# Router logits as native float32 matmuls with the tokens as stationary operand

## The chip, the cores and the metric

The kernel runs on one NeuronCore of a Trainium2 chip. The metric is device time in microseconds (us) of one execution. TensorE (PE in the rows, PEld for its weight loads), VectorE (DVE), ScalarE (ACT) and GpSimd (POOL) compute; SyncE (SP), ACT and POOL issue DMAs. TensorE's clock is granted at one of two levels here, 2.4 GHz (1.00 in the rows) or 1.2 GHz (0.50).

## The reference, cut to what matters

```python
x = attention(q, k, v)            # 4 batches, 8 heads, 576 tokens of 64: local and strided masks
                                  # -> x of [2304, 512]
do_compute = x @ w_skip > 0
logits = x[do_compute] @ w_gate   # [*, 8]
e_idx = argmax(logits, 1)
gate_w = softmax(logits)[e_idx]
y[e_idx == e] = gate_w * (relu(xc @ w1[e]) @ w2[e])     # 8 experts, 512 -> 1024 -> 512
x[do_compute] = xc + y
out = leaky_relu(x @ w_in, 0.01) @ w_out                # 512 -> 2048 -> 512
```

All of it is float32. The change touches `x @ w_skip` and `x @ w_gate`, nine columns together.

## The kernel before

Four stages follow one another, and almost nothing of one stage overlaps the next, since each needs all of the one before.

**Attention** (to 153.6 us in the profile): four batches with eleven groups of queries each. Line 1249 transposes q and k in chunks, L1262 and L1271 make the scores, L1283 transposes the probabilities, L1296 multiplies them with v: four heads in each group, a float32 product for each head. Its first chunks of q and k go from PSUM to SBUF on ScalarE (L750). Ahead of these copies ScalarE's program has one step of the router: it waits for the nine columns of router weights, `wg`, and rounds them to the high part of `wgs` (L800). VectorE makes the low part (L945).

**Router logits** (L1355 to L1388). There are 18 tiles of 128 tokens. `x_sb` has tokens on partitions, so each tile takes four PE transposes (L1369) into a PSUM bank, `XRT`. ScalarE copies the bank, rounded to float32r, to `xrh` (L819); VectorE subtracts that from the bank and leaves the rest in `xrl` (L1030). Two tiles make a round of 256 tokens. For each of the four chunks of 128 features TensorE runs two float32r matmuls (L1386), with the 18 columns of `wgs` (nine high, nine low) stationary and the 256 tokens of `xrh`, then of `xrl`, moving. The result has 18 partitions and 256 columns. ScalarE copies it to `lt` (L826), TensorE turns it back with two small transposes (L1376) into `LOG`, with tokens on partitions, and VectorE adds the two halves at the end (L1048, L1049). The turns back of a round stand two rounds behind its matmuls in TensorE's program.

**Router plan** (L1050 to L1125): some forty small VectorE steps, with two bursts of matmuls between (L1393, L1395: ranks; L1404: token lists), then gathers of tokens by GpSimd. **Experts** (L1431, L1445): float32, eight tiles of 160 tokens in this run. **MLP** (L1518, L1535): float32r in high and low parts.

The engines run their programs in order and meet at semaphores only. The last piece of `x_sb` is loaded by SyncE (L423, L425) after the last store of attention; tile 13 is the first that needs it. SyncE's program at the start issues q and k of batch 0, loads of v, then q and k of batch 1, and more loads of v; ScalarE takes its part of the second q (L795) between two groups of batch 0.

Of the kernel before, what the change touches and what calls it, by code (L numbers as in the profile page):

```python
# [5 lines left out]
F32 = mybir.dt.float32  # L6
F32R = mybir.dt.float32r
# [15 lines left out]
def attention_experts_mlp(nc, q, k, v, w_skip, w_gate, w1, w2, w_in, w_out, out):  # L23
# [66 lines left out]
    wg = at(keep, "wg", [P, KD, E + 1])  # L90
    wgs = at(keep, "wgs", [P, KD, 2 * (E + 1)], F32R)
    ZC = 20
# [32 lines left out]
    r = [region_a]  # L125
    xrh = at(r, "xrh", [P, 2, KD, 2 * P], F32R)
    xrl = at(r, "xrl", [P, 2, KD, 2 * P], F32R)
    lt = at(r, "lt", [2 * (E + 1), 2, 2 * P])
    ls = at(r, "ls", [P, NT, E + 1])
    lmax = at(r, "lmax", [P, NT])  # L130
# [65 lines left out]
    with ExitStack() as ctx:  # L196
# [3 lines left out]
        def sem(name):  # L200
            return ctx.enter_context(nc.semaphore(name))
# [28 lines left out]
        s_rt = sem("s_rt")  # L230
        s_wgh = sem("s_wgh")
        s_wgl = sem("s_wgl")
        s_rhi = sem("s_rhi")
        s_rlo = sem("s_rlo")
        s_lg = sem("s_lg")
        s_lt = sem("s_lt")
        s_bk = sem("s_bk")
        s_r = sem("s_r")
# [49 lines left out]
        OP = [bank[i][:, 0:4 * (DH + 1)].rearrange("m (h d) -> m h d", h=4) for i in (6, 7)]  # L288
        LW = 2 * (E + 1)
        XRT = [bank[i] for i in (0, 1, 6, 7)]  # L290
        LGT = [bank[i][0:LW, 0:2 * P] for i in (4, 5)]
        LOG = bank[2][:, 0:NT * LW].rearrange("p (t e) -> p t e", e=LW)
        NR = NT // 2
# [448 lines left out]
        def _(act):  # L742
# [55 lines left out]

            act.wait_ge(s_wg, 32)
            act.activation(wgs[:, :, 0:E + 1], wg[:, :, :], ACT.Copy).then_inc(s_wgh, 1)  # L800
            act.wait_ge(s_vz, 3)
# [10 lines left out]

            for i in range(NR + 2):
                for t in (2 * i, 2 * i + 1):
                    if t < NT:
                        act.wait_ge(s_rt, t + 1)
                        if i >= 2:
                            act.wait_ge(s_lg, i - 1)
                        act.activation(xrh[:, i % 2, :, (t % 2) * P:(t % 2 + 1) * P],  # L819
                                       XRT[t % 4].rearrange("d (c t) -> d c t", c=KD),  # L820
                                       ACT.Copy).then_inc(s_rhi, 1)
                if i >= 2:
                    act.wait_ge(s_lg, i - 1)
                    if i >= 4:
                        act.wait_ge(s_bk, i - 3)
                    act.activation(lt[:, i % 2, :], LGT[i % 2], ACT.Copy).then_inc(s_lt, 1)  # L826
            act.wait_ge(s_r, R_SHIFTED)
# [103 lines left out]
        def _(dve):  # L931
# [4 lines left out]
            for hs in range(2):  # L936
# [4 lines left out]
                if hs == 0:  # L941
                    dve.memset(kt[:, :, 2:4, :], 0.0).then_inc(s_vz, 1)
            dve.wait_ge(s_vz, 4)
            dve.wait_ge(s_wgh, 1)
            dve.tensor_tensor(wgs[:, :, E + 1:LW], wg[:, :, :], wgs[:, :, 0:E + 1].bitcast(F32),  # L945
                              ALU.subtract).then_inc(s_wgl, 1)

# [78 lines left out]

            for t in range(NT):
                dve.wait_ge(s_rhi, t + 1)
                w_ = slice((t % 2) * P, (t % 2 + 1) * P)
                dve.tensor_tensor(xrl[:, t // 2 % 2, :, w_],  # L1030
                                  XRT[t % 4].rearrange("d (c t) -> d c t", c=KD),
                                  xrh[:, t // 2 % 2, :, w_].bitcast(F32), ALU.subtract
                                  ).then_inc(s_rlo, 1)
            n_ = [0]

            def step(ins):
                n_[0] += 1
                ins.then_inc(s_r, 1)
                dve.wait_ge(s_r, n_[0])

            def free(ap, shape, axis):
                return ap.unsqueeze(axis).to_broadcast(shape)
# [9 lines left out]
            dve.tensor_tensor(sh[:, :, :], ls[:, :, 0:E], free(lmax[:, :], T3, 2), ALU.subtract  # L1052
                              ).then_inc(s_r, 1)
            n_[0] += 1
            assert n_[0] == R_SHIFTED
            step(dve.tensor_tensor(eq[:, :, :], ls[:, :, 0:E], free(lmax[:, :], T3, 2), ALU.is_equal))
            step(dve.tensor_tensor(eq[:, :, :], eq[:, :, :], free(c_pref[:, :], T3, 1), ALU.mult))
            dve.tensor_scalar(takes[:, :], ls[:, :, E], 0.0, None, ALU.is_gt).then_inc(s_r, 1)
            n_[0] += 1
# [171 lines left out]
        def _(pe):  # L1231
# [125 lines left out]

            pe.wait_ge(s_wgl, 1)
            for i in range(NR + 3):
                for t in (2 * i, 2 * i + 1):  # L1360
                    if t >= NT:
                        continue
                    for b in range(B):
                        if t == b * S // P:
                            pe.wait_ge(s_x[b], 32)
                    if t >= 4:
                        pe.wait_ge(s_rlo, t - 3)
                    for c in range(KD):
                        last = pe.transpose(XRT[t % 4][:, c * P:(c + 1) * P],  # L1369
                                            x_sb[:, t, c * P:(c + 1) * P], ident[:, :])  # L1370
                    last.then_inc(s_rt, 1)
                j = i - 3
                if j >= 0:
                    pe.wait_ge(s_lt, j + 1)
                    for u in range(2):
                        last = pe.transpose(LOG[:, 2 * j + u, :], lt[:, j % 2, u * P:(u + 1) * P],  # L1376
                                            ident[0:LW, 0:LW])
                    last.then_inc(s_bk, 1)
                j = i - 1
                if 0 <= j < NR:  # L1380
                    pe.wait_ge(s_rlo, 2 * j + 2)
                    if j >= 2:
                        pe.wait_ge(s_lt, j - 1)
                    for c in range(KD):
                        for n, xp in enumerate((xrh, xrl)):
                            last = pe.matmul(LGT[j % 2], wgs[:, c, :], xp[:, j % 2, c, :],  # L1386
                                             start=(c == 0 and n == 0), stop=(c == KD - 1 and n == 1))
                    last.then_inc(s_lg, 1)  # L1388

# [171 lines left out]
POOL_ALL = 27  # L1561
R_SHIFTED = 5
R_ONEHOT = 11
R_HALVES = 32
R_HOTS0 = 33
R_HOTS = 35

# [24 lines left out]
```

## Time and profile before

| | us |
|---|---|
| median of 3 runs | 782.5 |
| the runs | 781.97, 782.5, 1056.55 |
| profiled execution, its own time | 783.94 |
| its span, first to last instruction | 781.7 |
| TensorE busy | 720.1 (92%) |
| VectorE, ScalarE, GpSimd busy | 275.3, 261.9, 125.2 |
| mean granted TensorE clock | 0.967 |

Busy times are sums over the whole span, and stages differ: what a step is worth is read from the chain of waits, which follows the last instruction back to what released it. Where TensorE is busy in the router its instructions are small, and what matters is how far apart their starts are, not the length that the profile gives one of them, since neighbours overlap.

### The profile page before, as it was taken

Reading aid. Unit: us, or ns where it says so; the run is one execution under the profiler, and the core shown is the slowest. Engines: PE = TensorE matmul, PEld = TensorE weight load, DVE = VectorE, ACT = ScalarE, POOL = GpSimd, SP = SyncE. Lnnn points to the kernel's source line nnn. Section 1 sums busy time; section 2 is a strip of 40 time slices with the busy share of each in tenths; the row PEclk is TensorE's granted clock in tenths of the full one; section 3 lists DMA queues with packets and bytes.
Section 4 is the critical chain, followed back from the end, with each engine's and each line's share of the span. In section 5 each row is a group of like instructions: output and inputs, shape, how many; then the busy total and the mean of one; then the engine's idle time right before and its main releaser. Section 6 shows DMA issues by size and latency. Waiting matters only on the chain.

```text
span 781.7 us, 12704 instructions
## 1 busy us (share of the span) xinstructions
PE 720.1 (92%) x4627; PEld 667.3 (85%) x4627; DVE 275.3 (35%) x569; ACT 261.9 (33%) x521; POOL 125.2 (16%) x116
## 2 busy tenths in 40 slices
PE   2989999792999999994999999999999999999997
PEld 2888888771999999993898999999899998989986
DVE  4667567656000001002233232323323232332222
ACT  4687687351111112211223222322322232232222
POOL 2120100002855554403001000100100010000000
PEclk9999899895899999996999999999999999999999
DMA  8583756784799998924001200120120012001001
GB/s 174 115 182 97 183 127 168 239 284 151 266 313 314 317 317 307 303 91 136 3 1 40 82 1 1 41 81 1 42 80 0 0 40 80 0 0 41 1 0 41
DMA packets 74072, 91.05 MB, mean 116 GB/s; under 512 B 25745, under 2 KB 46737, under 8 KB 74034
## 3 DMA queue, kind: packets, MB, share of 16 engines
q1 hardware_dynamic: 68210, 74.46, 31.5%
q0 software_dynamic: 4768, 16.06, 6.4%
q8 instruction: 24, 0.39, 0.2%
q10 hardware_dynamic: 1056, 0.02, 0.1%
q14 instruction: 14, 0.11, 0.0%
HBM read 73.88 MB, written 16.65 MB: 116 GB/s over the span
## 4 chain that ended last, share of the span: by engine, by line
PE 82%; ACT 6%; DVE 4%; DMA 4%; issue 3%; ACTq 0%; POOL 0%; DVEq 0%; POOLq 0%; SPq 0%
PE psum L1518 26%; PE psum L1535 25%; PE psum L1431 9%; PE psum L1445 9%; ACT kt L750 4%; PE psum L1271 3%; PE psum L1296 2%; DMA wg<-in_moe_w_skip_dram 1%; PE psum L1249 1%; PE psum L1369 1%; DMA x_rows<-xo 1%; PE psum L1502 1%; PE psum L1386 1%; PE psum L1455 1%; PE psum L1283 1%
## 5 line engine op out<-in xcount | busy, mean ns | idle before, releaser
L1518 PE MATMUL psum<-x2h,wih 128*128 128x384 f32 x384 | 131.4, 342 | 1.4 <-DVE x2l L1191 1.4
L1209 DVE SCALAR_TENSOR_TENSOR g_act<-g_raw 128x384 f32<-128x384 f32 x96 | 53.6, 559 | 220.8 <-ACT g_raw L911 220.4
L1518 PE MATMUL psum<-x2h,wil 128*128 128x384 f32 x384 | 130.1, 339 | 0.0
L1518 PE MATMUL psum<-x2l,wih 128*128 128x384 f32 x384 | 129.7, 338 | 0.0
L911 ACT ACTIVATE g_raw<-psum 128x384 f32<-128x384 f32 x96 | 47.2, 492 | 236.6 <-PE psum L1518 236.6
L1535 PE MATMUL psum<-woh,g_l 128*128 128x512 f32 x288 | 114.0, 396 | 0.0
L1535 PE MATMUL psum<-wol,g_h 128*128 128x512 f32 x288 | 113.7, 395 | 0.0
L1535 PE MATMUL psum<-woh,g_h 128*128 128x512 f32 x288 | 112.2, 389 | 0.5 <-DVE g_l L1213 0.5
L1431 PE MATMUL psum<-xt,wring 128*128 128x160 f32 x512 | 81.6, 307 | 0.6 <-issue 0.6
L1445 PE MATMUL psum<-hp,wring 128*128 128x160 f32 x512 | 77.4, 299 | 0.0
L1518 PEld LDWEIGHTS psum<-x2h,wih 128*128 128x128 f32 x384 | 72.7, 189 | 5.4 <-DVE x2l L1191 1.8
L1518 PEld LDWEIGHTS psum<-x2l,wih 128*128 128x128 f32 x384 | 72.7, 189 | 3.4
L1431 PEld LDWEIGHTS psum<-xt,wring 128*128 128x128 f32 x512 | 74.8, 196 | 0.8 <-issue 0.8
L1213 DVE TENSOR_TENSOR g_l<-g_act,g_h 128x384 fp32r<-128x384 f32 x96 | 53.6, 558 | 56.9 <-ACT g_h L916 56.9
L1518 PEld LDWEIGHTS psum<-x2h,wil 128*128 128x128 f32 x384 | 72.6, 189 | 0.0
L1445 PEld LDWEIGHTS psum<-hp,wring 128*128 128x128 f32 x512 | 72.1, 190 | 0.0
L916 ACT ACTIVATE g_h<-g_act 128x384 fp32r<-128x384 f32 x96 | 50.4, 525 | 60.2 <-DVE g_act L1209 60.2
L1535 PEld LDWEIGHTS psum<-woh,g_l 128*128 128x128 f32 x288 | 54.0, 187 | 11.5
L1535 PEld LDWEIGHTS psum<-woh,g_h 128*128 128x128 f32 x288 | 54.1, 188 | 9.8 <-DVE g_l L1213 1.2
L1535 PEld LDWEIGHTS psum<-wol,g_h 128*128 128x128 f32 x288 | 54.0, 187 | 9.1
L859 ACT ACTIVATE hp<-psum 128x160 f32<-128x160 f32 x64 | 19.4, 303 | 99.9 <-PE psum L1431 99.9
L1271 PEld LDWEIGHTS psum<-kt,qt 128*96 128x96 f32 (+2 forms) x352 | 45.8, 180 | 2.2
(155 smaller groups left out, 814.1 us busy)
## 6 DMA issues: line engine op xcount, KB each, us to landing
wring<-in_moe_w_dram SPq DMA_DIRECT2D x64, 512.0 KB, 6.5
q_st<-in_q_dram SPq DMA_DIRECT2D x8, 576.0 KB
k_st<-in_k_dram SPq DMA_DIRECT2D x8, 576.0 KB
x<-x_rows SPq DMA_DIRECT2D x6, 768.0 KB, 5.2
y_rows<-zrow SPq DMA_DIRECT2D x1, 4480.0 KB
x_sb<-x_rows SPq DMA_DIRECT2D x4, 1024.0 KB, 6.7
stage<-in_moe_w_in_dram POOLq DMA_DIRECT2D x4, 1024.0 KB, 7.3
stage<-in_moe_w_out_dram POOLq DMA_DIRECT2D x4, 1024.0 KB, 8.6
```

Source lines behind the costliest of these rows:

```text
L750: last = act.activation(dst, src, ACT.Copy)
L859: act.activation(hp[:, f % 4, :], bank[f % 2][:, 0:TILE], ACT.Relu).then_inc(s_hp, 1)
L911: act.activation(g_raw[:, f % 2, :], bank[f % 2][:, 0:MT * P], ACT.Copy).then_inc(s_mr, 1)
L916: act.activation(g_h[:, f % 2, :], g_act[:, f % 2, :], ACT.Copy).then_inc(s_mh, 1)
L1209: dve.scalar_tensor_tensor(out=g_act[:, f % 2, :], in0=g_raw[:, f % 2, :], scalar=LEAK, in1=g_raw[:, f % 2, :], op0=ALU.mult, op1=ALU.max) ...
L1213: dve.tensor_tensor(g_l[:, f % 2, :], g_act[:, f % 2, :], g_h[:, f % 2, :].bitcast(F32), ALU.subtract).then_inc(s_ml, 1)
L1271: last = pe.matmul(bk[:, h, :], qt[:, pr, qs], kt[:, h % 2, pr, ks], start=False, stop=(h == 3))
L1296: last = pe.matmul(OP[g % 2][0:G["m"], h, :], pt[0:G["w"], g % 2, h, 0:G["m"]], vs[0:G["w"], g, h, :], start=True, stop=True)
L1431: last = pe.matmul(bank[f % 2][:, 0:TILE], wring[:, 2 * u_, w_], xt[:, T.par, c, :], start=(c == 0), stop=(c == KD - 1))
L1445: last = pe.matmul(Y[:, c, 0:TILE], wring[:, 2 * u_ + 1, w_], hp[:, f % 4, :], start=(f == 0), stop=(f == FC - 1))
L1518: last = pe.matmul(bank[f % 2][:, 0:MT * P], wt[:, c, f * P:(f + 1) * P], xp[:, T.par, c, :], start=(c == 0 and n == 0), stop=(c == KD - 1 ...
L1535: last = pe.matmul(bank[4 + j][:, :], gt[:, f % 2, j * P:(j + 1) * P], wt[:, f // 4, w_], start=(f == 0 and n == 0), stop=(f == FC2 - 1 an ...
```

## The change

The router weights stay float32 and are no longer split: the ScalarE and VectorE steps at the start are gone, and TensorE waits for `wg` itself. The transposed tokens are copied once from PSUM to `xr` in float32, even tiles by ScalarE and odd tiles by VectorE. The matmul has the 128 features by 128 tokens of `xr` as stationary operand and the nine columns of `wg` moving, four matmuls for a tile, in native float32. The result has tokens on partitions, so the copy to `lt`, the turn back and the adding of halves are gone, and the later steps read `LOG` from PSUM. TensorE's order is: transposes of tile t, then the matmuls of tile t - 2.

```diff
-            act.wait_ge(s_wg, 32)
-            act.activation(wgs[:, :, 0:E + 1], wg[:, :, :], ACT.Copy).then_inc(s_wgh, 1)
...
-            for i in range(NR + 2):
-                for t in (2 * i, 2 * i + 1):
-                    if t < NT:
-                        act.wait_ge(s_rt, t + 1)
...
-                        act.activation(xrh[:, i % 2, :, (t % 2) * P:(t % 2 + 1) * P],
-                                       XRT[t % 4].rearrange("d (c t) -> d c t", c=KD),
-                                       ACT.Copy).then_inc(s_rhi, 1)
...
-                    act.activation(lt[:, i % 2, :], LGT[i % 2], ACT.Copy).then_inc(s_lt, 1)
+            for t in range(0, NT, 2):
+                act.wait_ge(s_rt, t + 1)
+                if t >= 4:
+                    act.wait_ge(s_lgt, t - 3)
+                act.activation(xr[:, t % 4, :, :], XRT[t % 4].rearrange("d (c t) -> d c t", c=KD),
+                               ACT.Copy).then_inc(s_rta, 1)
...
-            dve.wait_ge(s_wgh, 1)
-            dve.tensor_tensor(wgs[:, :, E + 1:LW], wg[:, :, :], wgs[:, :, 0:E + 1].bitcast(F32),
-                              ALU.subtract).then_inc(s_wgl, 1)
...
-            for t in range(NT):
-                dve.wait_ge(s_rhi, t + 1)
...
-                dve.tensor_tensor(xrl[:, t // 2 % 2, :, w_],
-                                  XRT[t % 4].rearrange("d (c t) -> d c t", c=KD),
-                                  xrh[:, t // 2 % 2, :, w_].bitcast(F32), ALU.subtract
-                                  ).then_inc(s_rlo, 1)
+            for t in range(1, NT, 2):
+                dve.wait_ge(s_rt, t + 1)
+                if t >= 4:
+                    dve.wait_ge(s_lgt, t - 3)
+                dve.tensor_copy(xr[:, t % 4, :, :], XRT[t % 4].rearrange("d (c t) -> d c t", c=KD)
+                                ).then_inc(s_rtv, 1)
...
-            dve.wait_ge(s_bk, NR)
-            step(dve.tensor_copy(ls[:, :, :], LOG[:, :, 0:E + 1]))
-            step(dve.tensor_tensor(ls[:, :, :], LOG[:, :, E + 1:LW], ls[:, :, :], ALU.add))
-            step(dve.reduce_max(lmax[:, :], ls[:, :, 0:E], AX.X))
+            dve.wait_ge(s_lgt, NT)
+            step(dve.reduce_max(lmax[:, :], LOG[:, :, 0:E], AX.X))
...
-            pe.wait_ge(s_wgl, 1)
-            for i in range(NR + 3):
...
-                        last = pe.transpose(LOG[:, 2 * j + u, :], lt[:, j % 2, u * P:(u + 1) * P],
-                                            ident[0:LW, 0:LW])
...
-                            last = pe.matmul(LGT[j % 2], wgs[:, c, :], xp[:, j % 2, c, :],
-                                             start=(c == 0 and n == 0), stop=(c == KD - 1 and n == 1))
+            pe.wait_ge(s_wg, 32)
+
+            def logits(t):
+                if t % 2:
+                    pe.wait_ge(s_rtv, t // 2 + 1)
+                else:
+                    pe.wait_ge(s_rta, t // 2 + 1)
+                for c in range(KD):
+                    last = pe.matmul(LOG[:, t, :], xr[:, t % 4, c, :], wg[:, c, :],
+                                     start=(c == 0), stop=(c == KD - 1))
+                last.then_inc(s_lgt, 1)
+            for t in range(NT):
...
+                for c in range(KD):
+                    last = pe.transpose(XRT[t % 4][:, c * P:(c + 1) * P],
+                                        x_sb[:, t, c * P:(c + 1) * P], ident[:, :])
+                last.then_inc(s_rt, 1)
+                if t >= 2:
+                    logits(t - 2)
+            for t in (NT - 2, NT - 1):
+                logits(t)
```

The part left out ahead of the transposes keeps the waits for `x_sb` and waits, from tile 4 on, until the copy four tiles back has emptied the bank. The constants that count VectorE's steps go down by two.

## Rows read from the trace of the kernel before

**Rows 1.** The page's fourth part, the chain that ended last: shares by line.

```profile
PE psum L1518 26%; PE psum L1535 25%; PE psum L1431 9%; PE psum L1445 9%; ACT kt L750 4%; PE psum L1271 3%; PE psum L1296 2%; DMA wg<-in_moe_w_skip_dram 1%; PE psum L1249 1%; PE psum L1369 1%; DMA x_rows<-xo 1%; PE psum L1502 1%; PE psum L1386 1%; PE psum L1455 1%; PE psum L1283 1%
```

**Rows 2.** Chain of waits in order of time, end of attention and router: start, us, what.

```profile
153.62 3.68 PE psum L1369 x16
...
164.66 0.87 PE psum L1369 x8
165.53 0.22 PE psum L1376 x2
165.76 1.04 PE psum L1386 x8
...
175.51 0.34 DVE ls L1048
...
176.23 0.31 DVE lmax L1050
```

**Rows 3.** Single lines' instructions on TensorE: counts, duration ns min/median/max, first and last start.

```profile
L1369 PE MATMUL psum<-ident,x_sb x72: 270/273/477, 153.6 to 171.7; 128*128 128x128 f32 x72
...
L1386 PE MATMUL psum<-xrh,wgs x36: 276/280/507, 157.0 to 174.2; 128*18 128x256 f32 x36
...
L1296 PE MATMUL psum<-vs,pt x352: 222/248/421, 31.0 to 149.6; 128*96 128x65 f32 x96, 126*126 126x65 f32 x64, 72*72 72x65 f32 x16
```

**Rows 4.** TensorE's timeline, merged, near 143 and near 90 us: start, us, operation, count.

```profile
143.32 0.99 PE L1296 MATMUL psum<-vs,pt 126*126 126x65 f32 x8
144.15 0.29 PE L1262 MATMUL psum<-maskb,identb 72*72 72x288 bf16 x1
...
87.32 1.17 PE L1249 MATMUL psum<-ident,k_in 72*128 72x72 f32 x8
...
90.90 1.81 PE L1296 MATMUL psum<-vs,pt 126*126 126x65 f32 x8
92.50 0.63 PE L1262 MATMUL psum<-maskb,identb 96*96 96x512 bf16 x1
```

**Rows 5.** Busy time by stretch: PE, PEld, DVE, ACT, POOL; then granted clock, DMA share, GB/s.

```profile
86.30:89.60 3.30, 3.30 (x22) 3.16 (x21) 1.93 (x6) 2.32 (x5) 1.89 (x1) 0.50 0.80 185
...
93.10:96.50 3.40, 3.40 (x39) 3.33 (x38) 2.33 (x8) 1.10 (x4) 0.00 (x0) 1.00 0.60 171
...
153.60:157.00 3.40, 3.38 (x16) 3.28 (x16) 1.38 (x2) 1.71 (x3) 1.84 (x11) 0.50 0.46 156
...
157.90:175.40 17.50, 17.18 (x144) 14.02 (x141) 9.80 (x16) 10.10 (x24) 0.00 (x0) 1.00 0.89 296
```

**Rows 6.** The router's copy and subtraction: duration ns min/median/max, first and last start.

```profile
L819 ACT ACTIVATE xrh<-psum x18: 592/597/597, 154.8 to 172.0; 128x512 fp32r<-128x512 f32 x18
...
L1030 DVE TENSOR_TENSOR xrl<-psum,xrh x18: 680/691/693, 155.4 to 172.8; 128x512 fp32r<-128x512 f32 x18
```

**Rows 7.** Timeline of the first 41 us: what surrounds the wait for wg.

```profile
9.85 1.22 DVE L940 COPY k_in<-k_st 72x2048 f32<-72x2048 f32 x1 [2.08 <-DMA k_st<-in_k_dram]
...
11.96 0.23 ACT L800 ACTIVATE wgs<-wg 128x36 fp32r<-128x36 f32 x1 [8.83 <-DMA wg<-in_moe_w_skip_dram]
...
13.61 2.81 ACT L750 ACTIVATE kt<-psum 64x288 f32<-64x288 f32 x4 [0.30 <-PE psum L1249]
...
16.08 0.51 SPq L391 DMA_DIRECT2D q_st<-in_q_dram  x1
...
22.68 1.88 POOL L624 COPY q_in<-q_st 72x2048 f32<-72x2048 f32 x1 [13.95 <-DMA q_st<-in_q_dram]
...
34.16 0.48 SPq L391 DMA_DIRECT2D q_st<-in_q_dram  x1
...
40.62 1.04 ACT L795 ACTIVATE q_in<-q_st 72x1024 f32<-72x1024 f32 x1
```

**Rows 8.** SyncE's last load of x_sb, by the timeline, and the landing times of all eight.

```profile
159.80 0.53 SPq L425 DMA_DIRECT2D x_sb<-x_rows  x1
...
DMA to landing us min/median/max: 5.9/7.8/10.0
```

More of the change, by code:

```diff
@@ L90, in attention_experts_mlp @@
     wg = at(keep, "wg", [P, KD, E + 1])
-    wgs = at(keep, "wgs", [P, KD, 2 * (E + 1)], F32R)
     ZC = 20
@@ L125, in attention_experts_mlp @@
     r = [region_a]
[L126 to L129, printed above, removed]
+    xr = at(r, "xr", [P, 4, KD, P])
     lmax = at(r, "lmax", [P, NT])
@@ L230, in attention_experts_mlp @@
         s_rt = sem("s_rt")
[L231 to L237, printed above, removed]
+        s_rta = sem("s_rta")
+        s_rtv = sem("s_rtv")
+        s_lgt = sem("s_lgt")
         s_r = sem("s_r")
@@ L288, in attention_experts_mlp @@
         OP = [bank[i][:, 0:4 * (DH + 1)].rearrange("m (h d) -> m h d", h=4) for i in (6, 7)]
-        LW = 2 * (E + 1)
         XRT = [bank[i] for i in (0, 1, 6, 7)]
-        LGT = [bank[i][0:LW, 0:2 * P] for i in (4, 5)]
-        LOG = bank[2][:, 0:NT * LW].rearrange("p (t e) -> p t e", e=LW)
+        LOG = bank[2][:, 0:NT * (E + 1)].rearrange("p (t e) -> p t e", e=E + 1)
         NR = NT // 2
@@ L811, in _ @@
                 probs_out(B - 1, g)
-            for i in range(NR + 2):
-                for t in (2 * i, 2 * i + 1):
-                    if t < NT:
-                        act.wait_ge(s_rt, t + 1)
-                        if i >= 2:
-                            act.wait_ge(s_lg, i - 1)
-                        act.activation(xrh[:, i % 2, :, (t % 2) * P:(t % 2 + 1) * P],
-                                       XRT[t % 4].rearrange("d (c t) -> d c t", c=KD),
-                                       ACT.Copy).then_inc(s_rhi, 1)
[L822 to L825, printed above, removed]
-                    act.activation(lt[:, i % 2, :], LGT[i % 2], ACT.Copy).then_inc(s_lt, 1)
+            for t in range(0, NT, 2):
[4 more added lines that the diff above has]
+                               ACT.Copy).then_inc(s_rta, 1)
             act.wait_ge(s_r, R_SHIFTED)
@@ L1024, in _ @@
                 both(normalised(B - 1, g))
-            for t in range(NT):
-                dve.wait_ge(s_rhi, t + 1)
-                w_ = slice((t % 2) * P, (t % 2 + 1) * P)
-                dve.tensor_tensor(xrl[:, t // 2 % 2, :, w_],
-                                  XRT[t % 4].rearrange("d (c t) -> d c t", c=KD),
-                                  xrh[:, t // 2 % 2, :, w_].bitcast(F32), ALU.subtract
-                                  ).then_inc(s_rlo, 1)
+            for t in range(1, NT, 2):
[4 more added lines that the diff above has]
+                                ).then_inc(s_rtv, 1)
             n_ = [0]
@@ L1046, in _ @@
             step(dve.memset(ohb[:, :, :], 0.0))
-            dve.wait_ge(s_bk, NR)
-            step(dve.tensor_copy(ls[:, :, :], LOG[:, :, 0:E + 1]))
-            step(dve.tensor_tensor(ls[:, :, :], LOG[:, :, E + 1:LW], ls[:, :, :], ALU.add))
-            step(dve.reduce_max(lmax[:, :], ls[:, :, 0:E], AX.X))
-            dve.tensor_tensor(sh[:, :, :], ls[:, :, 0:E], free(lmax[:, :], T3, 2), ALU.subtract
+            dve.wait_ge(s_lgt, NT)
+            step(dve.reduce_max(lmax[:, :], LOG[:, :, 0:E], AX.X))
+            dve.tensor_tensor(sh[:, :, :], LOG[:, :, 0:E], free(lmax[:, :], T3, 2), ALU.subtract
                               ).then_inc(s_r, 1)
@@ L1055, in _ @@
             assert n_[0] == R_SHIFTED
-            step(dve.tensor_tensor(eq[:, :, :], ls[:, :, 0:E], free(lmax[:, :], T3, 2), ALU.is_equal))
+            step(dve.tensor_tensor(eq[:, :, :], LOG[:, :, 0:E], free(lmax[:, :], T3, 2), ALU.is_equal))
             step(dve.tensor_tensor(eq[:, :, :], eq[:, :, :], free(c_pref[:, :], T3, 1), ALU.mult))
-            dve.tensor_scalar(takes[:, :], ls[:, :, E], 0.0, None, ALU.is_gt).then_inc(s_r, 1)
+            dve.tensor_scalar(takes[:, :], LOG[:, :, E], 0.0, None, ALU.is_gt).then_inc(s_r, 1)
             n_[0] += 1
@@ L1355, in _ @@
             pe.wait_ge(s_xo, NG * B)
-            pe.wait_ge(s_wgl, 1)
-            for i in range(NR + 3):
[L1360 to L1375, printed above, removed]
-                        last = pe.transpose(LOG[:, 2 * j + u, :], lt[:, j % 2, u * P:(u + 1) * P],
-                                            ident[0:LW, 0:LW])
[L1378 to L1385, printed above, removed]
-                            last = pe.matmul(LGT[j % 2], wgs[:, c, :], xp[:, j % 2, c, :],
-                                             start=(c == 0 and n == 0), stop=(c == KD - 1 and n == 1))
-                    last.then_inc(s_lg, 1)
@@ new lines, in _ @@
+            pe.wait_ge(s_wg, 32)
[9 more added lines that the diff above has]
+            for t in range(NT):
+                for b in range(B):
+                    if t == b * S // P:
+                        pe.wait_ge(s_x[b], 32)
+                if t >= 4:
+                    if t % 2:
+                        pe.wait_ge(s_rtv, t // 2 - 1)
+                    else:
+                        pe.wait_ge(s_rta, t // 2 - 1)
+                for c in range(KD):
[4 more added lines that the diff above has]
+                    logits(t - 2)
@@ L1561 @@
 POOL_ALL = 27
[L1562 to L1566, printed above, removed]
+R_SHIFTED = 3
+R_ONEHOT = 9
+R_HALVES = 30
+R_HOTS0 = 31
+R_HOTS = 33
 _INS = ['q', 'k', 'v', 'moe_w_skip', 'moe_w_gate', 'moe_w1', 'moe_w2', 'moe2_w_in', 'moe2_w_out']
```

## The prediction

> **What bounds the kernel now.** I read the page's chain of waits first. The logits stage is small in it: its two TensorE lines hold 1% of the span each, and the MLP's two lines 26% and 25% [rows 1]. But the stages don't overlap, so what the router takes is added to the end in full. The wait for the router weights stands in the same chain with 1% [rows 1], so the change touches the chain at two places.
>
> The chain in order of time comes next. The router begins at 153.62 us. In the steady state a round of two tiles is 0.87 for eight transposes, 0.22 for the two turns back and 1.04 for eight matmuls, 2.13 us or 1.07 for a tile [rows 2]. The logits are whole when VectorE starts on them at 175.51, and the maximum starts at 176.23 [rows 2]. From 153.62 to there are 22.6 us: this is what the change rebuilds. TensorE sets the pace in it: 17.18 us busy out of 17.50, VectorE 9.80 and ScalarE 10.10 [rows 5].
>
> Third, the counts tell how products are issued. A transpose is one instruction (72 = 18 tiles of four), a float32r product is one (36 for `xrh`, nine rounds of four), but L1296 has 352 instructions for four batches, eleven groups and four heads, that is 176 products [rows 3]. So a native float32 product is two instructions here. Four products of the change are eight instructions for a tile, 144 in all, each behind a load of 128 columns.
>
> Last, the clock. It is 0.50 when the router starts and 1.00 from 157.9 on [rows 5].
>
> **The sum, term by term.**
>
> *Transposes* stay: 72. At the full clock eight take 0.87 us, four 0.435 [rows 2]. At the low one sixteen take 3.68, which holds a first one that starts from rest; twice the warm value, 0.87 for four, agrees with it [rows 2].
>
> *Products.* The trace has none with nine columns moving. Nearest is L1296 with 126 by 126 stationary and 65 moving, also float32 and also two instructions for a product. Eight of these instructions are 0.83 us apart from the next group at the full clock (143.32 to 144.15) and 1.60 at the low one (90.90 to 92.50) [rows 4]. That is 104 and 200 ns each. The float32r matmuls move 256 columns in 1.04/8 = 130 ns [rows 2], so 65 columns aren't what takes 104 ns; even doubled for float32 they would take 66. What remains is the load of 126 columns, and the change has the same load with two columns more. Going from 65 to nine moving columns then gives nothing back. Bounds from both sides: L1376 moves only 18 columns under a load of 128 and still takes 0.22/2 = 110 ns at the full clock [rows 2]; and if an instruction didn't overlap the next at all, it would take the 421 ns recorded for L1296 [rows 3]. The lower end I take from a stream that hides its loads: 109 ns warm and 218 cold, as a transpose, which is no cheaper, so nothing lower is shown. I take L1296 scaled by 128/126, 0.84 us for a tile warm and 1.62 cold, since it is the same kind of instruction in an unbroken run.
>
> The Trainium skill (TensorE: Matmul & The Clock Gate, LDWEIGHTS) gives a weight load as its columns over 1.2, 107 ns for 128, without a clock in it. The warm row agrees with it and the cold row, 200 ns for 126, doesn't; by the page's figure alone the cold tile would be 0.87 + 8 x 0.107 = 1.73 us and the stage 31 us.
>
> *A tile* is 0.435 + 0.84 = 1.27 us at the full clock, against 1.07 before, and 0.87 + 1.62 = 2.49 at the low one. So the change loses even warm; the clock decides by how much.
>
> *Which clock.* The low one holds at the start. I compare what TensorE did around the changes of level. From 153.6 it ran sixteen transposes of 128 columns on 128 rows and the first 256-column matmuls, without a gap, and the clock was up at 157.9 [rows 5]. From 86.3 to 89.6 it was as busy, 3.30 us of 3.30, and the clock stayed at 0.50 [rows 5]; its work there was the like of a burst of 65-column products and of transposes of 72 columns on 72 rows [rows 4]. At 93.1 the clock was up again [rows 5], after products of 128 columns and the burst at 90.90 [rows 4]. In the changed router, three tiles of transposes (2.6 us) are followed by eight instructions that load for 200 ns and move nine columns, and from then on 1.62 of the 2.49 us of each tile are such loads. Of the three stretches it resembles the one at 86.3, and is thinner. I take the low clock for the whole stage.
>
> The Trainium skill (TensorE: Matmul & The Clock Gate, PE-mode transpose) says that transposes don't count as work for the clock as matmuls do. The rise at 157.9 came with 3.4 us of transposes and only 0.9 of matmuls before it, which speaks against the rule in that form; by it the stage would be at the low clock too, with the same sum.
>
> *The stage.* 18 x 2.49 = 44.8 us. It starts at 153.6 and is over at 198.4, and the maximum starts 0.1 later, at 198.5, instead of 176.23: 22.3 us later. In this the two VectorE steps of 0.72 us (175.51 to 176.23) and the pipeline's tail of copy and turn back are already counted as gone.
>
> *The copies* don't bind. One for a tile, by turns on two engines; the nearest rows are the rounding copy, 597 ns, and the subtraction, 691 [rows 6]. Each engine has two tiles, 2.5 us even warm, for one of these. The matmuls of a tile stand behind the transposes of two later tiles, so TensorE doesn't wait for a copy either, and the last tile's copy runs beside the products of the tile before (1.62 us). Later steps read `LOG` from PSUM in place of SBUF; I cost it at nothing, with 0.3 us at most over four steps. The last piece of `x_sb` is issued at 159.80 and lands by 10.0 us later at the latest [rows 8]; tile 13 is reached after 13 x 2.49 us, at about 186, and warm at about 169. No wait in the first case and little in the second.
>
> *The start.* ScalarE stands 8.83 us for `wg` and reaches its first copy only at 12.0 [rows 7]. Without the wait it copies both q chunks before 11. Then the k chunks are late next: `k_in` is complete at 9.85 + 1.22 = 11.07, two chunks later (0.8 us, the first copies being done) ScalarE copies k at 11.87 where it did at 13.61 [rows 7]. That is 1.7 us gained at 14 us. But SyncE's queue is unmoved: it issues the second half of batch 1's q at 34.16, and ScalarE takes that at 40.62 [rows 7]. A q load issued at 16.08 was waited for until 22.68 [rows 7], 6.6 us, so this one lands at some 40.8, as late as it is needed now. ScalarE would come to it 1.7 us sooner and stand there, with the copies and exponentials of the next groups behind it. I count 0.2 us as kept, and 1.7 as the end of the range. The removed VectorE step at 17 us hides in a wait.
>
> *Sum.* 22.3 - 0.2 = +22.1 us. The plan, the experts and the MLP follow as before; the DMA queues are quiet by then, and a later router meets no transfer that it didn't meet. Where the clock rises in the expert stage moves by up to a microsecond either way, by chance. The profiled execution took 783.94 us (span 781.7, 2.2 around it), 1.4 over the median of the runs. 782.5 + 22 = **804.5 us**. With 0.200 to 0.220 us for an instruction, the start between 0 and 1.7, and 1 us of chance, this case reaches from 799 to 811.
>
> **The rivals.**
>
> *Full clock from 157.9 (not slower).* The place is the first 4.3 us of the router. If steady occupation of TensorE is enough, loads included, the clock rises as before. At low clock are then three tiles' transposes (2.6 us) and the first tile's products (1.6), to 157.8; there remain 15 x 0.435 + 17 x 0.84 = 20.8 us, to 178.6, and the maximum starts at 178.8, 2.6 us late; with the start, +2.4: 785, from 782 to 789. For it: TensorE has no gap in the stage, and the rise before 93.1 came with the 65-column burst in it [rows 4, 5]. Against it: the stretch from 86.3 [rows 5]. Every tile at the full clock saves 2.49 - 1.27 = 1.2 us, so from six tiles on the kernel is within 2% (15.7 us) of before: that is the point from which it decides. The Trainium skill (TensorE: Matmul & The Clock Gate, Why this matters for your kernels) has the rule that continuous work on TensorE brings full throughput and that gaps lose it; by that rule this rival is the forecast, and the trace agrees with it at 157.9 but not at 86.3 to 89.6.
>
> *The clock rises in part of the stage*, at the start or in passing, and falls again, since what follows is as thin: 790 to 798. For it: the start, with three tiles of pure transposes, is near what came before the rise at 157.9.
>
> *One instruction for a product.* If the form with few moving columns is issued once, a tile is 0.87 + 0.81 cold, the stage 30 us and the time 790; warm it is 0.86 a tile, and 777 to 779. Against it stand the 352 of L1296, and the two instructions of each float32 product in both expert lines. This is also the case in which the change does what it says at a price that the trace shows nowhere.
>
> **How the numbers follow.** Low clock throughout: 0.68. Full clock from the beginning: 0.17. Partly: 0.08. One instruction or another saving: 0.05. The rest, 0.02, is for a cost above my range, say a matmul that doesn't overlap the next load. The likeliest one's own range, 799 to 811, holds 0.65; with the partial case and the upper part of the warm rival, from 785, it comes to 0.8. Over 2% (above 798.2), about what a measurement of this kernel can tell from no change: 0.68 + 0.02, and nothing from the partial case, 0.70. Within 2%: 0.17 + 0.08 + 0.04. Faster by over 2% (below 766.9) isn't reached by any case: 0.01.
>
> **What would show it.** Right: 144 matmuls on the logits line with a load each, the granted clock 0.50 from 153 to about 198, eight of them in 1.6 us; transposes 72, at 0.87 for four; the start of the maximum at 198; ScalarE's first k copy near 11.9 and its take of q at 40.4 to 40.8 after an idle of over a microsecond. Wrong: a clock of 1.00 inside the router; 72 matmuls; intervals under 180 ns at the low clock (the load is then hidden or cheaper); attention over at 152 (the start's gain kept). The stage's length and the granted clock together tell the cases apart.

## The result, and the profile after

The changed kernel takes 804.19 us (median of 4 runs, 803.66 to 807.68), the kernel before 783.22 beside it (4 runs, 781.97 to 1056.55). The ratio is 1.0275, with a 95% interval of 1.0251 to 1.0299: some 21 us slower. Medians, here and below, are of all runs; ratios leave out single runs that fell into a slower state, here the one of 1056.55. Without it the kernel before has 782.50, which is also the median that the forecast of 804.5 started from.

The first view is the chain of waits in order of time, from the end of attention to the maximum: start, us, what.

```profile
152.65 2.20 PE psum L1354 x12
154.85 1.51 PE psum L1340 x8
156.36 0.95 PE psum L1354 x4
157.30 1.51 PE psum L1340 x8
158.81 0.95 PE psum L1354 x4
...
191.65 4.93 PE psum L1340 x24
...
196.68 0.32 DVE lmax L1024
```

L1354 are the transposes, L1340 the logits' products. A tile is one pair of these pieces and comes every 2.453 us (fifteen of them from 154.85 to 191.65). In [rows 2] a round of two tiles took 2.13. The maximum starts at 196.68 instead of 176.23, which is 20.45 us later and nearly the whole loss.

Second, the single lines: engine, operation, count, duration in ns (minimum, median, maximum), first and last start, shapes.

```profile
L1340 PEld LDWEIGHTS psum<-wg,xr x144: 333/333/337, 154.4 to 196.1; 128*128 128x128 f32 x144
L1340 PE MATMUL psum<-wg,xr x144: 222/362/362, 154.6 to 196.2; 128*128 128x9 f32 x144
...
L805 ACT ACTIVATE xr<-psum x9: 597/597/597, 153.3 to 189.2; 128x512 f32<-128x512 f32 x9
L1008 DVE COPY xr<-psum x9: 691/692/692, 154.0 to 191.7; 128x512 f32<-128x512 f32 x9
```

Seventy-two products are 144 instructions, each with a load of 128 columns, though only nine columns move. The copies are 9 for each engine and short beside two tiles of 2.453 us. A recorded 333 ns for a load overlaps its neighbours; the rate is in the chain, eight in 1.51 us.

Third, busy time by stretch: PE, PEld, DVE, ACT, POOL; then the granted clock, DMA share, GB/s.

```profile
152.65:153.35 0.70, 0.70 (x6) 0.70 (x7) 0.00 (x0) 0.01 (x1) 0.47 (x4) 0.99 0.96 322
153.35:190.00 36.65, 36.65 (x182) 36.65 (x180) 5.53 (x8) 5.37 (x9) 1.37 (x8) 0.50 0.70 240
...
175.00:196.00 21.00, 21.00 (x104) 21.00 (x104) 2.85 (x5) 1.90 (x4) 0.00 (x0) 0.50 0.40 149
```

The second row is the one to dwell on. TensorE is busy 36.65 us of 36.65, without a gap, and the granted clock is 0.50 all that time. The kernel before had 1.00 from 157.9 on [rows 5]. The first row shows something else: this router began at the full clock and lost it 0.70 us later, in the middle of its first transposes. That is why the twelve of them took 2.20 us and not the 2.82 that they take where the clock is low from the start (experiment 1).

Fourth, the timeline where the wait for `wg` was: start, us, engine, line, operation, and in brackets the idle time before it and what ended it.

```profile
8.74 1.28 ACT L740 ACT_TABLE_LOAD   x1 [8.74 <-PE psum L1223]
...
11.91 2.80 ACT L740 ACTIVATE kt<-psum 64x288 f32<-64x288 f32 x4 [0.65 <-PE psum L1223]
...
33.88 0.48 SPq L381 DMA_DIRECT2D q_st<-in_q_dram  x1
...
39.75 1.06 ACT L785 ACTIVATE q_in<-q_st 72x1024 f32<-72x1024 f32 x1 [0.43 <-DMA q_st<-in_q_dram]
```

The load of ScalarE's table at 8.74 is new at this place (it used to lie in the wait) and delays nothing that anyone waits for. The first k copy starts 1.7 us earlier than in [rows 7]. Ahead of 39.75 ScalarE stands for q for 0.43 us; before, it didn't stand there at all. The router begins at 152.65, 0.97 us earlier than in [rows 2].

### The profile page after: what moved, and what is told of

Its sections match the earlier page's. It is cut to its first block, busy times and chain, and to the rows that moved or that the text cites. A ratio compares the mean times of both kernels' runs of the same rounds, so it can differ in the third digit from the quotient of the medians.

```text
span 801.4 us, 12767 instructions
## 1 busy us (share of the span) xinstructions
PE 743.5 (93%) x4681; PEld 694.2 (87%) x4681; DVE 268.9 (34%) x557; ACT 255.2 (32%) x502; POOL 125.4 (16%) x116
## 4 chain that ended last, share of the span: by engine, by line
PE 81%; SPq 7%; DVE 3%; ACT 3%; issue 3%; DMA 3%; POOL 0%; ACTq 0%; DVEq 0%; POOLq 0%
PE psum L1490 25%; PE psum L1507 25%; PE psum L1403 9%; PE psum L1417 9%; PE psum L1340 3%; SPq L373 3%; SPq L368 2%; PE psum L1354 2%; ACT kt L740 2%; PE psum L1245 2%; PE psum L1270 2%; PE psum L1474 1%; PE psum L1427 1%; PE psum L1257 1%; DMA q_st<-in_q_dram 1%
## 5 line engine op out<-in xcount | busy, mean ns | idle before, releaser
L1183 DVE SCALAR_TENSOR_TENSOR g_act<-g_raw 128x384 f32<-128x384 f32 x96 | 53.7, 559 | 220.4 <-ACT g_raw L891 219.9
L1187 DVE TENSOR_TENSOR g_l<-g_act,g_h 128x384 fp32r<-128x384 f32 x96 | 53.7, 559 | 56.9 <-ACT g_h L896 56.9
L1245 PEld LDWEIGHTS psum<-kt,qt 128*96 128x96 f32 (+2 forms) x352 | 47.6, 187 | 2.2
```

What stands on the lines that cost most here:

```text
L1183: dve.scalar_tensor_tensor(out=g_act[:, f % 2, :], in0=g_raw[:, f % 2, :], scalar=LEAK, in1=g_raw[:, f % 2, :], op0=ALU.mult, op1=ALU.max) ...
L1187: dve.tensor_tensor(g_l[:, f % 2, :], g_act[:, f % 2, :], g_h[:, f % 2, :].bitcast(F32), ALU.subtract).then_inc(s_ml, 1)
L1245: last = pe.matmul(bk[:, h, :], qt[:, pr, qs], kt[:, h % 2, pr, ks], start=False, stop=(h == 3))
```

## The experiments

**The theory:** the loss comes from 128-column loads with almost nothing moving behind them, which leave the clock low. **Its rivals:** the load or the number of instructions costs what it costs at any clock, float32 itself is dear, or the earlier part of the kernel does it. Medians of the kernel before, run on the same chips as each group: 783.57 us (experiments 1 to 4), 783.36 (5 to 8) and 782.21 (9).

**1. More columns behind the same loads.** Only the moving side of the changed kernel is altered: the nine weight columns are read 14 times, so each instruction moves 126 columns. Instructions and loads stay as they are.

```diff
+        REP = 14
...
-                    last = pe.matmul(LOG[:, t, :], xr[:, t % 4, c, :], wg[:, c, :],
+                    last = pe.matmul(bank[2][:, t * (E + 1):(t + REP) * (E + 1)].rearrange(
+                                         "p (r e) -> p r e", e=E + 1), xr[:, t % 4, c, :],
+                                     wg[:, c:c + 1, :].to_broadcast([P, REP, E + 1]),
                                      start=(c == 0), stop=(c == KD - 1))
```

> The changed kernel, with the nine weight columns repeated 14 times in the moving operand, 126 columns instead of 9; the copies fall on columns of LOG that the next tiles overwrite. Loads, instructions and order are unchanged. Theory (the loads set the pace, the thin stream keeps the clock low): at the low clock an instruction costs 213 ns with 9 columns, and 126 columns at 1.7 ns each also fit in it, so the stage is no longer for that; but now the stream is wide, the clock rises some microseconds into the router and stays up. A tile then takes 0.435 + 8 x 0.112 = 1.33 us, the stage some 26 to 28 us instead of 44, and the kernel 785 to 789 us. Rival A (loads keep the clock low whatever is moved): clock 0.50 throughout, 804 us. Rival B (moved columns cost time, since they don't overlap the load): 0.85 + 8 x 0.42 = 4.2 us a tile at the low clock, over 830 us.

Measured: 787.56 us (6 runs), ratio 1.0053 (1.0030 to 1.0077). Fourteen times the moved columns make the kernel 16.6 us faster than the changed one. Its chain of waits:

```profile
153.31 2.82 PE psum L1357 x12
156.13 0.97 PE psum L1341 x8
157.10 0.44 PE psum L1357 x4
157.53 0.89 PE psum L1341 x8
158.43 0.44 PE psum L1357 x4
...
178.91 0.32 DVE lmax L1025
```

And two of its stretches and its single line:

```profile
158.00:163.00 5.00, 5.00 (x47) 5.00 (x47) 1.07 (x3) 1.19 (x2) 0.00 (x0) 1.00 0.51 156
163.00:176.00 13.00, 13.00 (x120) 13.00 (x119) 3.34 (x5) 2.98 (x5) 0.00 (x0) 1.00 1.05 361
...
L1341 PEld LDWEIGHTS psum<-wg,xr x144: 190/192/337, 155.7 to 178.4; 128*128 128x128 f32 x144
L1341 PE MATMUL psum<-wg,xr x144: 273/275/399, 155.9 to 178.5; 128*128 128x126 f32 x144
```

Same 144 loads, same float32, TensorE again busy without a gap; only the moved columns differ, and the clock is 1.00. A tile is 0.44 + 0.89 = 1.33 us instead of 2.453. So of the loss of 20.6 us (804.19 - 783.57), 16.6 hang on the clock and 4.0 (787.56 - 783.57) remain at the full one. Both rivals of this experiment fall. Nor is it one execution alone: the mean granted clock of a whole execution is 0.960 to 0.972 in these six runs and 0.933 to 0.943 in the changed kernel's four. One thing it doesn't show: the clock rose at 156.2, when twelve transposes and hardly a product had run, so the rise itself isn't the wide columns' doing. That it then stayed is for the next two experiments to weigh.

**2. Is it the level at the start, or what the stage does?** Ten matmuls whose result nobody reads, 512 columns of bfloat16 each, go ahead of the changed router's first wait, so that it begins with the full clock.

```diff
+        FILLERS = 10
...
+            for _ in range(FILLERS):
+                pe.matmul(bank[1][:, :], identb[:, :],
+                          maskb[:, 0:1, :].to_broadcast([P, 4, P]), start=True, stop=True)
             pe.wait_ge(s_xo, NG * B)
```

> The changed kernel with ten bf16 matmuls of 512 columns, whose results nobody reads, in TensorE's idle time before the router, so that the router starts at the full clock. The router is unchanged. Theory (the thin stream doesn't hold the clock): it is 1.00 at the first transposes and falls to 0.50 within a few microseconds, nearly the whole stage is run low, 800 to 804 us. Rival C (the clock was low only because it was low at the start; an engine without gaps keeps it): 1.00 throughout, a tile 1.27 us, 782 to 785 us.

Measured: 799.25 us (4 runs), ratio 1.0222 (1.0185 to 1.0259). The chain of waits, at the start and where it turns:

```profile
153.31 1.53 PE psum L1358 x12
154.84 0.87 PE psum L1344 x8
...
161.33 0.80 PE psum L1344 x8
162.12 0.49 PE psum L1358 x4
162.62 0.80 PE psum L1344 x8
163.41 0.95 PE psum L1358 x4
164.36 1.51 PE psum L1344 x8
```

The clock is 1.00 from the start and goes to 0.50 at 163.3, in the middle of an unchanged, gapless stream. A tile is 0.49 + 0.80 = 1.29 us before that point and 0.95 + 1.51 = 2.46 behind it. So the stream doesn't only fail to raise the clock, it doesn't hold it. I had put the fall a few microseconds in; it came after 10, and the total came out 0.75 us below my range. The 10 us are those of one execution, the fastest of the four (796.55 us, mean granted clock 0.955); the others took up to 804.73 us at 0.943 to 0.948, so how long the clock holds isn't fixed. Rival C falls. These two tiles are also the cleanest price of the clock: the same twelve instructions, 1.17 us more for a tile.

**3. More instructions.** The first two products of each tile are issued once more ahead of the real ones: six for a tile in place of four.

```diff
+                for c in (0, 1):
+                    pe.matmul(LOG[:, t, :], xr[:, t % 4, c, :], wg[:, c, :], start=True, stop=True)
                 for c in range(KD):
```

> The changed kernel with six products for a tile instead of four: the first two are computed once more ahead and overwritten. Same results. Theory (each native float32 product costs two weight loads of 213 ns at the low clock): 36 products more, 36 x 2 x 0.213 = +15.4 us, 819.6 us. Rival D (a fixed cost for a tile, such as a wait for a copy or the turn from transposes to products, makes up the lost time): clearly less than +10 us.

Measured: 818.87 us (4 runs), ratio 1.0455 (1.0426 to 1.0483); 14.7 us above the changed kernel, 819.6 was expected. The chain of waits (L1356 transposes, L1340 the added instructions, L1342 the real ones):

```profile
154.26 2.82 PE psum L1356 x12
157.08 0.51 PE psum L1340 x4
157.59 0.89 PE psum L1342 x8
...
160.70 0.54 PE psum L1340 x4
161.24 1.71 PE psum L1342 x8
162.95 0.94 PE psum L1356 x4
163.89 0.66 PE psum L1340 x4
164.55 1.71 PE psum L1342 x8
```

A tile is 0.94 + 0.66 + 1.71 = 3.31 us, some 0.85 more than 2.453, which is four instructions of 213 ns. Rival D falls: a native product is paid for by its instructions, none is free. The execution also shows what the prediction called the partial case: the clock is 1.00 from 157.3 to 160.7 and then 0.50 again. It lasts 3.4 us of the stage's 57. The rise came as in experiment 1, behind twelve transposes; there the wide stream kept it to the end of the stage, here the narrow one lost it. The changed kernel ran the same twelve and got no such rise, but it didn't begin alike: in experiments 1 and 3 the clock had fallen before the router began (at 152.8 and 153.9 us), in the changed kernel it fell at 153.35, inside the twelve, and in experiment 5 at 155.75, 0.26 us into its router, which didn't rise either. In experiment 9 it also fell inside, at 152.0, and came back at 155.4, but there 256 columns were moving from 154.25 on. Why the moment of the fall should matter no run shows.

**4. The start alone.** The kernel before, with only the wait for `wg` and the splitting of the weights moved behind attention.

```diff
-            act.wait_ge(s_wg, 32)
-            act.activation(wgs[:, :, 0:E + 1], wg[:, :, :], ACT.Copy).then_inc(s_wgh, 1)
...
+            act.wait_ge(s_wg, 32)
+            act.activation(wgs[:, :, 0:E + 1], wg[:, :, :], ACT.Copy).then_inc(s_wgh, 1)
```

The lines taken out stood ahead of the attention loop, the lines put in stand ahead of the router's copies. The subtraction for `wgs`' lower half moves in the same way on VectorE (not shown).

> The kernel before with one part of the change alone: ScalarE's wait for the router weights and the two steps that split them stand behind attention instead of at the start; the router itself is unchanged. Theory (the start gains 1.7 us, of which the late load of q of batch 1 takes most back): attention is over 0.8 to 1.0 us sooner, as in the changed kernel, and the kernel takes 781.5 to 782.5 us beside 783. Rival E (all of it is lost later, or the start's gain of the changed kernel was chance): 783, no difference.

Measured: 784.42 us (12 runs), ratio 1.0005 (0.9987 to 1.0022). No gain, where 781.5 to 782.5 was expected; at the ends of the interval it is 1.0 us faster or 1.7 slower. ScalarE comes to q early and stands there:

```profile
39.82 1.06 ACT L795 ACTIVATE q_in<-q_st 72x1024 f32<-72x1024 f32 x1 [0.93 <-DMA q_st<-in_q_dram]
```

The take is 0.8 us earlier than before's 40.62, yet this profile's router begins at 154.67, 1 us later than [rows 2]. Between the two the clock was 0.50 from 53.7 to 63.9 and from 122.0 to 128.8, 17 us in all; the kernel before had one such stretch in attention, 86.2 to 93.1. All profiles together say the same. The router begins at 153.62 and 152.60 in the two kernels that have the wait at the start (before and experiment 8), and between 151.23 and 155.49 in the nine that don't. That scatter is larger than the gain, so the 0.97 us of the changed kernel's one profile isn't shown to be the wait's doing. Of rival E nothing is refuted.

**5. The orientation without native float32.** The changed router's orientation, but with the operands split again: `xrh` and `xrl` (float32r) stationary, the 18 split weight columns moving; `REP` is 1. Eight products of one instruction each for a tile, so again 144 loads.

```diff
-                    last = pe.matmul(LOG[:, t, :], xr[:, t % 4, c, :], wg[:, c, :],
-                                     start=(c == 0), stop=(c == KD - 1))
+                    for n, xp in enumerate((xrh, xrl)):
+                        last = pe.matmul(bank[2][:, t * LW:(t + REP) * LW].rearrange(
+                                             "p (r e) -> p r e", e=LW), xp[:, t % 4, c, :],
+                                         wgs[:, c:c + 1, :].to_broadcast([P, REP, LW]),
+                                         start=(c == 0 and n == 0), stop=(c == KD - 1 and n == 1))
```

> The new orientation with the old arithmetic: tokens of xrh and xrl (float32r high and low parts) stationary, the 18 split weight columns moving, results with tokens on partitions, halves added by VectorE as before. Eight instructions for a tile, one for each product, each behind a load of 128 columns. Theory (what is costly in native float32 is that a product is two instructions with a float32 load each): if a float32r load takes the same 112 ns, the tile is that of the changed kernel and thin too, 804 us at the low clock; if it takes half (one cycle a column), the tile is 0.435 + 8 x 0.056 = 0.88 us at the full clock and 1.8 at the low one, and the kernel 790 to 795 us, since 18 columns moved keep the clock low in most of it.

Measured: 806.55 us (4 runs), ratio 1.0291 (1.0260 to 1.0321). Its chain and its lines:

```profile
160.66 1.51 PE psum L1354 x8
162.17 0.97 PE psum L1367 x4
163.13 1.51 PE psum L1354 x8
...
L1354 PEld LDWEIGHTS psum<-wgs,xrh x72: 287/333/337, 157.8 to 199.6; 128*128 128x128 f32 x72
L1354 PE MATMUL psum<-wgs,xrh x72: 362/362/382, 157.8 to 199.6; 128*128 128x18 f32 x72
```

With float32 gone, the loss stays: the same 333 ns for a load, the same 1.51 for eight, a tile of 2.47 us, clock 0.50.

**6. The same with 126 moved columns.** `REP` is 7: the 18 columns are read seven times.

```diff
-        REP = 1
+        REP = 7
```

> The same with the 18 columns repeated seven times in the moving operand, 126 columns. If a float32r load takes half a float32 one: full clock from about 157 us, a tile 0.88 us, the stage 19 to 20 us with VectorE's adding, 2 to 3 us under the kernel before: 780 to 782 beside 783.5. If it takes the same: a tile of 1.33 us and 787 to 788 us, as with the float32 form.

Measured: 788.80 us (6 runs), ratio 1.0104 (1.0057 to 1.0150). Clock 1.00 from 155.3, a tile of 0.45 + 0.85 = 1.30 us:

```profile
157.57 0.85 PE psum L1354 x8
158.41 0.46 PE psum L1367 x4
```

Experiment 1 again, in the other number format: 17.75 us between narrow and wide. But two of the six runs took 795.22 and 797.42 us, at a mean granted clock of 0.955 and 0.950 beside 0.963 to 0.967 in the other four. They left no trace, so that the wide stream holds the clock is shown for the traced executions, and not for every one.

**7. The best of the new orientation.** Experiment 6 with the ten fillers of experiment 2 ahead of it (`FILLERS = 10`).

> The same again, with the ten unread matmuls before the router that hold the clock. If the float32r load is the cheap one: the first three tiles run at the full clock as well, about 1.5 us less than without them, 778 to 781 us, the fastest version. If not: 786 us.

Measured: 786.61 us (12 runs, 781.08 to 793.58), ratio 1.0039 (1.0016 to 1.0062). The router takes 25.4 us (153.28 to the maximum at 178.65), and it is still 2.8 more than before's 22.6. None of the versions tried in this orientation gets under the kernel before: even at the full clock a tile is 1.30 us there and 1.07 in [rows 2].

**8. Fillers in the kernel before.** The same ten, ahead of its router, nothing else.

> The kernel before with the ten unread matmuls alone. Its router runs its first 4.3 us at the low clock, which are 2.1 us too many: 781 to 782 us if the clock is held through the gap, 783.5 if not or if the router then waits for the last piece of x_sb instead. It tells how much of e7 is owed to the new form.

Measured: 782.93 us (12 runs), ratio 1.0000 (0.9985 to 1.0014). The profile's router takes 21.4 us (152.60 to 173.97) in place of 22.6, with the clock at 1.00 from its start, and in the total nothing of that can be measured. The interval reaches from 1.2 us faster to 1.1 slower, so the 1.2 of the profile may be there or not. (Experiment 4's profile has the same router and happened to begin it at the full clock: 21.80 us, from 154.67 to 176.47, again without a gain in the total.) Above all, the clock that the kernel before starts its router with is worth little to it.

**9. Native float32 without the orientation.** The kernel before, its nine weight columns stationary and 256 tokens moving, but no split: plain copies by turns, as in the change, and four native products for a round.

```diff
-                        for n, xp in enumerate((xrh, xrl)):
-                            last = pe.matmul(LGT[j % 2], wgs[:, c, :], xp[:, j % 2, c, :],
-                                             start=(c == 0 and n == 0), stop=(c == KD - 1 and n == 1))
+                        last = pe.matmul(LGT[j % 2], wg[:, c, :], xr[:, j % 2, c, :],
+                                         start=(c == 0), stop=(c == KD - 1))
```

> Native float32 and no split, but in the orientation of the kernel before: the router's nine weight columns are the stationary operand (9-column loads) and the 256 tokens of a round move. It separates native float32 from the orientation. My theory (the loss comes from the 128-column loads and the few moved columns behind them, and the clock that this stream leaves low, not from float32): each product is two instructions that move 256 columns at 107 ns each at full clock; eight instructions a round take 1.7 us, with the transposes' 0.87 and the turns' 0.22 some 2.8 us a round, or 1.4 us a tile beside 1.07 before; the granted clock is 1.00 from about 158 us on, as in the kernel before, and the router stage is 4 to 7 us longer than before's 22.6. Total 786 to 790 us. Rival F (native float32 itself is what costs: low clock with it in any orientation): the stage takes over 40 us at a clock of 0.50 and the total is about 804 us. Rival G (two instructions of native float32 are no dearer than the two or three split ones, since the split's own copies go): total 781 to 785 us, no difference from before.

Measured: 789.12 us (6 runs), ratio 1.0093 (1.0071 to 1.0114). Its chain (L1358 transposes, L1365 turns back, L1375 products), its line and a stretch of it:

```profile
160.52 0.22 PE psum L1365 x2
160.74 1.82 PE psum L1375 x8
162.56 1.02 PE psum L1358 x8
163.59 0.22 PE psum L1365 x2
...
L1375 PEld LDWEIGHTS psum<-xr,wg x72: 87/91/137, 154.2 to 179.3; 128*9 128x9 f32 x72
...
163.00:180.00 17.00, 17.00 (x100) 8.96 (x98) 3.54 (x6) 4.66 (x12) 0.00 (x0) 1.00 1.06 378
```

Two instructions for a product here as well (72 for 36), with loads of nine columns and the clock at 1.00. Eight of them take 1.82 us where the float32r ones took 1.04 [rows 2]; a round is 3.06 us in place of 2.13, and the router 29.55 (151.23 to 180.78) in place of 22.6. These 6.95 us are the 6.9 of the totals. The price of an instruction is 1.82/8 = 228 ns; the 107 ns that I had written down don't even give my own 1.7 us for eight, only twice that does, so the total was right and this term wasn't. Rivals F and G both fall: in this orientation native float32 costs a third of what the change loses, at an unchanged clock. In the change's own orientation experiment 5 leaves it nothing: there an instruction behind a 128-column load costs the same in either format.

## Why the prediction was right

**Two instructions for a product, each with its load of 128 columns:** right, 144. Experiment 3 adds that each further one costs 213 ns at the low clock, and experiment 5 that one with a float32r load of the same width costs no less.

**The tile:** forecast 2.49 us at the low clock, measured 2.453 (0.95 + 1.51; I had 0.87 + 1.62). The chain draws the line between the two kinds a little elsewhere; twelve instructions in 2.453 are 204 ns each, which is the 200 for 126 columns of [rows 4] with two columns more. The full-clock tile, forecast 1.27, is 1.29 with nine columns in experiment 2.

**The clock:** right in the main, and it was the step that decided. It stayed at 0.50 from 153.35 to the end of the stage, as the stretch at 86.3 in [rows 5] had suggested and not as the rise at 157.9 did. Wrong was "the low one holds at the start": the router began at 1.00. The comparison itself was weaker than the prediction makes it, and that the choice came out right is in part luck. The stretch at 86.3 wasn't only narrow products and small transposes, since TensorE's timeline of the kernel before also has in it

```profile
88.76 0.63 PE L1262 MATMUL psum<-maskb,identb 96*96 96x512 bf16 x1
```

with 512 moved columns. Experiments 1 and 6 show by one altered size, with experiments 2 and 3 beside them, what the comparison of stretches only made likely: in the traced executions the wide stream keeps the full clock and the narrow one loses it. Experiment 2 goes further than the prediction: the stream loses the full clock when it is given it. The rival with the full clock (785) is what experiment 1 built on purpose, and it took 787.56; its tiles were 1.33 us with 126 columns, not 1.27. The Trainium skill (TensorE: Matmul & The Clock Gate, Why this matters for your kernels) has it that continuous work brings full throughput; 36.65 us busy of 36.65 at 0.50 disagree, so continuous work alone doesn't bring it here. The load rule of the same page in the Trainium skill (LDWEIGHTS: columns over 1.2, which I work out to an estimate of 107 ns for 128) agrees with the full clock only: eight instructions in 0.80 to 0.85 us, but 1.51 us at the low one. The Trainium skill's sentence that transposes don't count as work for the clock in the way that matmuls do (same page, PE-mode transpose) gets no support: in experiments 1 and 3 the clock rose (156.2 and 157.3) when the stage had run twelve transposes and next to no products (from 156.13 and 157.08).

**The stage:** forecast 44.9 us, measured 44.03 (152.65 to 196.68). The 0.037 us of the tile account for 0.7 of it.

**The start:** the term that isn't borne out. I kept 0.2 us of the 1.7. The k copy came as forecast (11.91 for 11.87), and the wait moved to q as forecast, but q was taken at 39.75 and not at 40.4 to 40.8, after 0.43 us of idle and not over one: the load landed 5.9 us after its issue at 33.88, where I had taken 6.6 from another load. In the profile the router began 0.97 us earlier. Experiment 4 finds no gain in the medians, and its interval allows 1.0 us at most. That the prediction came within 0.3 us of the median is therefore partly luck: the stage was 0.9 us shorter than forecast, and the router's start alone scatters over 4 us between profiles (151.23 to 155.49), where I had allowed 1 us for chance. The stated range is also wider than its own terms: 144 instructions at 200 to 220 ns, the start and 1 us of chance give 801.6 to 808.2, and not 799 to 811.

**What was costed at nothing** was nothing: the copies bind nowhere, from the start of the maximum to the expert stage it was 20.68 us before and is 20.46 now, and from there to the MLP 168.99 and 168.84. The wait for `x_sb` at tile 13 didn't occur.

**The partial clock** didn't occur in the changed kernel's profile (the router's first 0.70 us apart) but did in experiment 3, for 3.4 us, and in experiment 2, where fillers had set it up, for 10: it is real, and was worth 4.9 us there (804.19 - 799.25).

## What to carry to other kernels

Make the operand with many columns the moving one: with the nine weight columns stationary the float32 router took 29.55 us, with the 128 tokens stationary 44.03. A matmul that loads 128 columns to move nine costs its load, and a long run of such matmuls can sit at half the clock with TensorE fully busy while its busy share reads 100%, so read the granted clock beside it. When a change swaps the operands, price it at both clocks and look in the trace for a stretch as thin as the new one: here the clock was four fifths of the loss (16.6 of 20.6 us) and the number format, taken in the new orientation, no part of it.

## What the hardware showed beyond that

- Columns moved behind a 128-column load are nearly free at the full clock: 126 in place of nine made a tile 1.33 us instead of 1.29, 0.04 us for eight instructions.
- A gapless stream lost the full clock after 10 us (experiment 2, 153.3 to 163.3), although TensorE never paused; in experiment 3 it took 3.4. Why the one held longer stays open. The 2.20 us of idle ahead of the router, at 151.1 to 153.3, had not cost it.
- The low clock outlived the router: in the changed kernel it lasted to 221.6, 4.5 us into the expert stage, which begins at 217.14. With the wide stream of experiment 1 there was again a low stretch from 183.5 to 204.0, 4.9 us into its expert stage. The kernel before has such a stretch too, from 178.4 to 202.3, 5.4 us into its expert stage, so that part is paid by every version.
